# Attention scores as one fp32 matmul per tile, with q padded by zeros per head and the keys of two heads stacked

## The chip, the cores and the metric

The kernel runs on one core of a Trainium2 chip. The metric is the device time of one execution in microseconds (us); the time of a version is the median of several runs. A core has five engines that run side by side and wait for each other by semaphores: TensorE (PE, with its weight loads shown apart as PEld), VectorE (DVE), ScalarE (ACT), GpSimd (POOL) and SyncE (SP), which here only issues DMA transfers.

## The reference

Three stages follow each other. Only the first is touched by the change.

```python
# attention: 2 batches x 8 heads, 768 positions, 64 values per head
scores = scale * np.matmul(q, k.transpose(0, 1, 3, 2))
keep = is_sink | in_window            # 4 sink keys, the last 128 positions
scores = np.where(keep, scores, -1e9)
a = exp(scores - max) / (sum + 1e-9)
attn = np.matmul(a, v)
# x = attn as 1536 tokens x 512; a top-1 mixture of 8 experts (512 -> 1024 -> 512)
# then a dense pair of layers 512 -> 2048 -> 512 with a leaky relu
```

## The kernel before

The 16 heads are worked off one after the other, and each head in six tiles of 128 query positions. Because of the window and the sinks a tile needs only 128 (tile 0), 256 (tile 1) or 288 keys (tiles 2 to 5: 32 sinks, the block before and the own block). For a tile TensorE computes the scores, VectorE adds the mask and takes the row's maximum (L1110), ScalarE takes the exponential (L567), TensorE transposes the probabilities (L725), ScalarE copies four transposed blocks at a time (L575), and TensorE multiplies them with the values (L753, and L756 for the four sink blocks of a head, whose end is the end of the head). VectorE then divides by the sums (L1133).

TensorE works in one written order: transposes of tile t, scores of tile t+3, value products of earlier tiles, then small pieces of the routing. So the scores run three tiles ahead, the exponentials two, and everything an engine waits for holds up all that is behind it in its own order.

The scores are taken in a reduced fp32 form (fp32r), twice. q and k of a head are loaded twice each, into the upper and the lower 64 partitions (L271, L272). VectorE makes rounded copies of q and k (`q_high` L1033, `k_high` L1037), GpSimd the remainders (`split_low`, L408 for q and L412 for k); the stationary tile `q_st` holds rounded q above its remainder, and two matmuls (L717 against `k_hi`, L718 against `k_lo`) sum all four products. VectorE does this for head h+1 between the mask tiles 0, 1 and 2 of head h.

SyncE loads in a written order: q and k for head h+2, values for head h+1 once head h-1 is done (`load_v`, waits `head_done`), and now and then a piece of 1 MB of the expert weights (`load_piece`) and a store of finished tokens (`store_x`). ScalarE and GpSimd split one 512-wide chunk of those weights per head (L533, L456).

After head 15 come the routing (about 31 us, little work on many engines), the experts, and the dense layers. They are bound by TensorE and are not touched, except for semaphore counts.

Of the kernel before, what the change touches and what calls it, by code (L numbers as in the profile page):

```python
# [5 lines left out]
F32 = mybir.dt.float32  # L6
F32R = mybir.dt.float32r
# [21 lines left out]
VONES = DEN  # L29
# [5 lines left out]
VW = DEN + D  # L35
# [12 lines left out]
def attn_moe_mlp(nc, qT, kT, v, vs, n_sink, window, emb, tau, w1, w2, w_in, w_out, out):  # L48
# [3 lines left out]
    with ctx:  # L52
# [22 lines left out]
        q_raw = [s1(f"q_raw{i}", [P, S], F32) for i in range(2)]  # L75
        k_raw = [s1(f"k_raw{i}", [P, KC], F32) for i in range(2)]
        q_st = [s1(f"q_st{i}", [P, S], F32R) for i in range(2)]
        k_hi = [s1(f"k_hi{i}", [P, KC], F32R) for i in range(2)]
        k_lo = [s1(f"k_lo{i}", [P, KC], F32R) for i in range(2)]
        v_sb = [s1(f"v_sb{i}", [P, VW], F32) for i in range(2)]  # L80
# [14 lines left out]
        gp = p_head[1][:, :, :].rearrange("p t w -> p (t w)")[:, 0:S]  # L95
        mx = s1("mx", [P, 1], F32)
# [103 lines left out]
        raw0_in = [sem(f"raw0_in{i}") for i in range(4)]  # L200
        raw_in = [sem(f"raw_in{i}") for i in range(4)]
        hi_done, lo_done = sem("hi_done"), sem("lo_done")
# [10 lines left out]
            sem("placed_done"), sem("rows_done"), sem("x_stored"), sem("pads_stored"), sem("gate_stored"))  # L213
# [42 lines left out]
        def v_and_ones(h, j):  # L256

            return bass.AP(v_sb[h % 2], j * D, [[VW, P], [VONES - j * D, 2], [1, D]])

# [5 lines left out]
        def _(sp):  # L265
            sp.drain().then_inc(stored, DMA_AHEAD)

            def load_qk(h):
                s = h % 2
                for rows in (slice(0, D), slice(D, P)):  # L270
                    sp.dma_start(q_raw[s][rows, :], qT[h]).then_inc(qk_in[s], 16)  # L271
                    sp.dma_start(k_raw[s][rows, :], kT[h]).then_inc(qk_in[s], 16)  # L272

            def load_v(h):
                sp.dma_start(v_sb[h % 2][:, 0:DEN], v[h]).then_inc(v_in[h % 2], 16)
                sp.dma_start(v_blk[h % 2][:, 0:VB], vs[h]).then_inc(v_in[h % 2], 16)
# [12 lines left out]
            def store_x(m):  # L289
# [3 lines left out]
                sp.dma_start(dst, x_pair[m % 2][:, :, :]).then_inc(x_stored, 16)  # L293
# [7 lines left out]
            load_qk(0)  # L301
            sp.dma_start(scal[:, 0, :], n_sink.bitcast(I32).partition_broadcast(P)).then_inc(scal_in, 16)
            sp.dma_start(scal[:, 1, :], window.bitcast(I32).partition_broadcast(P)).then_inc(scal_in, 16)
            sp.dma_start(tau_f[:, :], tau.partition_broadcast(P)).then_inc(scal_in, 16)
            load_qk(1)
# [1218 lines left out]
```

## Time and profile before

| what | us |
|---|---|
| median of three runs | 712.55 |
| lowest and highest run | 711.53, 716.58 |
| the profiled execution | 706.73 |
| its span in the trace | 705.0 |
| PE busy in the span | 618.7 (88%) |
| DVE busy | 349.5 (50%) |
| ACT busy | 288.1 (41%) |
| POOL busy | 211.2 (30%) |

The trace begins with the first instruction and its span is 1.7 us shorter than the execution's time. Matmuls overlap in the array, so the share of a busy PE is not its share of peak; how long one matmul occupies the array is read from the distance of the starts of two that follow each other. "q1" of the DMA part is the queue that SyncE fills.

### The profile page before, as it was taken

The numbers are of one execution on the slowest core, as the hardware profiler recorded it, in microseconds if no ns is written. First come the engines' busy times: TensorE is split into PE (matmuls) and PEld (weight loads), VectorE is DVE, ScalarE is ACT, GpSimd is POOL, SyncE is SP. The second block draws the span as 40 slices with busy tenths as digits, with TensorE's granted clock in tenths as the row PEclk, the third lists the DMA queues.
The fourth block names the chain that finished last, engine by engine and source line by source line (L and its number), as shares of the span: only waits on it lengthen the run. The fifth ranks groups of instructions, "written<-read, shape, count | busy, mean of one in ns | idle before, by whom it ended". The sixth has DMA issues, their size and how long they took to land.

```text
span 705.0 us, 10356 instructions
## 1 busy us (share of the span) xinstructions
PE 618.7 (88%) x3122; PEld 513.4 (73%) x3123; DVE 349.5 (50%) x730; ACT 288.1 (41%) x556; POOL 211.2 (30%) x248
## 2 busy tenths in 40 slices
PE   0878968877559999999999948999999999999996
PEld 0767857766447887887787736888878888788885
DVE  4867858692729425485926454333342222322222
ACT  0555645544128335466726433333242222322222
POOL 5866756541027424365635440000000000000000
PEclk9999989888569999999999977999999999999999
DMA  8698876716318713573934446000030000100001
GB/s 190 186 272 179 176 188 156 196 41 105 83 31 288 255 54 110 203 277 133 354 123 159 160 136 251 1 1 0 1 106 14 0 0 0 60 0 0 0 0 60
DMA packets 39936, 80.12 MB, mean 114 GB/s; under 512 B 5272, under 2 KB 15512, under 8 KB 39392
## 3 DMA queue, kind: packets, MB, share of 16 engines
q1 hardware_dynamic: 37104, 70.55, 34.5%
q0 software_dynamic: 2800, 9.19, 3.9%
q8 instruction: 14, 0.23, 0.1%
q14 instruction: 18, 0.15, 0.1%
HBM read 68.71 MB, written 11.02 MB: 113 GB/s over the span
## 4 chain that ended last, share of the span: by engine, by line
PE 44%; issue 19%; DVE 9%; POOL 9%; POOLq 7%; DMA 6%; ACT 3%; DVEq 2%; SPq 1%; ACTq 0%
PE bank L923 13%; PE bank L924 13%; PE bank L925 13%; DMA k_raw<-in_kT 5%; POOL x_blk L467 2%; DVE k_hi L1037 2%; POOLq L481 2%; POOL loB L513 2%; POOL loA L513 2%; PE bank L753 1%; POOL k_lo L412 1%; POOLq L489 1%; PE bank L725 1%; DVE s_m L1110 1%; PE bank L981 1%
## 5 line engine op out<-in xcount | busy, mean ns | idle before, releaser
L1474 DVE TENSOR_TENSOR g_sb<-g_sb,bank 128x512 f32<-128x512 f32 x48 | 33.0, 687 | 144.4 <-ACT g_sb L681 144.4
L681 ACT ACTIVATE g_sb<-bank 128x512 f32<-128x512 f32 x48 | 28.7, 598 | 149.1 <-PE bank L925 149.1
L923 PE MATMUL bank<-yT_hi,hiA 128*128 128x512 f32 x192 | 75.6, 394 | 1.5 <-DVE yT_lo L1465 1.5
L923 PE MATMUL bank<-hiB,gT_hi 128*128 128x512 f32 x192 | 75.3, 392 | 0.5 <-DVE gT_lo L1476 0.3
L924 PE MATMUL bank<-yT_lo,hiA 128*128 128x512 f32 x192 | 75.4, 393 | 0.0
L925 PE MATMUL bank<-yT_hi,loA 128*128 128x512 f32 x192 | 75.2, 392 | 0.0
L924 PE MATMUL bank<-loB,gT_hi 128*128 128x512 f32 x192 | 74.7, 389 | 0.0
L925 PE MATMUL bank<-hiB,gT_lo 128*128 128x512 f32 x192 | 74.7, 389 | 0.0
L567 ACT ACTIVATE p_head<-s_m,nmax 128x288 f32<-128x288 f32 (+1 forms) x96 | 47.2, 505 | 63.0 <-DVE nmax L1110 62.6
L1414 DVE TENSOR_TENSOR loB<-raw,hiB 128x512 fp32r<-128x512 f32 x64 | 55.0, 895 | 24.9 <-ACT hiB L612 24.6
L725 PE MATMUL bank<-ident,p_head 128*128 128x128 f32 x176 | 41.9, 315 | 23.2 <-ACT p_head L567 21.6
L753 PE MATMUL bank<-v_sb,pT 128*128 128x128 f32 x352 | 59.7, 294 | 0.0
L717 PE MATMUL bank<-k_hi,q_st 128*128 128x288 f32 (+1 forms) x96 | 38.8, 405 | 17.7 <-issue 14.5
L753 PEld LDWEIGHTS bank<-v_sb,pT 128*128 128x128 f32 x352 | 52.9, 209 | 0.0
L1414 DVE TENSOR_TENSOR loA<-raw,hiA 128x512 fp32r<-128x512 f32 x48 | 43.8, 960 | 14.2 <-ACT hiA L612 13.9
L1476 DVE TENSOR_TENSOR gT_lo<-g_sb,gT_hi 128x512 fp32r<-128x512 f32 x48 | 33.2, 692 | 33.5 <-ACT gT_hi L684 33.5
L725 PEld LDWEIGHTS bank<-ident,p_head 128*128 128x128 f32 x176 | 23.0, 158 | 36.7 <-ACT p_head L567 34.9
L1110 DVE CUSTOM_DVE_ANT_0 s_m<-bank,mask 128x288 f32<-128x288 f32 (+1 forms) x96 | 38.6, 418 | 17.2 <-PE bank L718 16.4
L612 ACT ACTIVATE hiB<-raw 128x512 fp32r<-128x512 f32 x80 | 44.8, 621 | 5.2 <-issue 5.2
L684 ACT ACTIVATE gT_hi<-g_sb 128x512 fp32r<-128x512 f32 x48 | 30.3, 632 | 36.2 <-DVE g_sb L1474 36.2
L923 PEld LDWEIGHTS bank<-yT_hi,hiA 128*128 128x128 f32 x192 | 36.5, 190 | 9.6 <-issue 1.9
L923 PEld LDWEIGHTS bank<-hiB,gT_hi 128*128 128x128 f32 x192 | 36.0, 188 | 9.6 <-DVE gT_lo L1476 2.2
(227 smaller groups left out, 1366.3 us busy)
## 6 DMA issues: line engine op xcount, KB each, us to landing
raw<-in_w SPq DMA_DIRECT2D x32, 1024.0 KB, 6.3
k_raw<-in_kT SPq DMA_DIRECT2D x32, 224.0 KB, 4.8
q_raw<-in_qT SPq DMA_DIRECT2D x32, 192.0 KB, 4.4
raw<-in_w_in SPq DMA_DIRECT2D x4, 1024.0 KB, 4.9
raw<-in_w_out SPq DMA_DIRECT2D x4, 1024.0 KB, 9.0
v_sb<-in_v SPq DMA_DIRECT2D x16, 192.0 KB, 3.0
x_tokens<-x_pair SPq DMA_DIRECT2D x8, 384.0 KB, 7.1
y_in<-y_tokens SPq DMA_DIRECT2D x12, 256.0 KB, 4.0
```

What stands on the lines that cost most here:

```text
L567: act.activation(p_head[h % 2][:, i, 0:w], s_m[t % 3][:, 0:w], ACT.Exp, bias=nmax[:, t % 3:t % 3 + 1], scale=-1.0).then_inc(exp_done, 1)
L612: act.activation(hi_w[:, j * WCH:(j + 1) * WCH], raw[:, j * WCH:(j + 1) * WCH], ACT.Copy).then_inc(whi_done, 1)
L717: pe.matmul(s_ps[t % 3][:, 0:w], lhs, k_hi[s][:, c:c + w], start=True, stop=False)
L725: mm = pe.transpose(pT_ps[g % 2][:, b % 4 * P:(b % 4 + 1) * P], src, ident[:, :])
L753: mm = pe.matmul(x_and_den(h, i), lhs, v_and_ones(h, i - b % 2), start=(b == 0), stop=False, skip_group_check=True)
L923: pe.matmul(ps, lhs_hi, rhs_hi, start=first_, stop=False)
L924: pe.matmul(ps, lhs_hi, rhs_lo, start=False, stop=False)
L925: return pe.matmul(ps, lhs_lo, rhs_hi, start=False, stop=last_)
L1110: dve.tensor_tensor_reduce(s_m[t % 3][:, 0:w], s_ps[t % 3][:, 0:w], m[:, 0:w], -SCALE, 3.0e38, ALU.add, ALU.min, nmax[:, t % 3:t % 3 + 1]) ...
L1414: dve.tensor_tensor(lo_w[:, at], raw[:, at], hi_w[:, at].bitcast(F32), ALU.subtract).then_inc(signal, 1)
L1474: dve.tensor_tensor(g_sb[f % 2][:, :], g_sb[f % 2][:, :], g_ps[f % 2][:, :], ALU.max).then_inc(leaky_done, 1)
L1476: dve.tensor_tensor(gT_lo[f % 2][:, :], g_sb[f % 2][:, :], gT_hi[f % 2][:, :].bitcast(F32), ALU.subtract).then_inc(glo_done, 1)
```

## The change

Per pair of heads there is now one tile `kv` of 128 partitions: the keys of the even head stand in partitions 0 to 63, those of the odd head in 64 to 127, and behind them the values of both. `q_zp` holds q of the even head in the upper half and zeros in the lower, and q of the odd head in the lower half under zeros. One plain fp32 matmul per tile, `q_zp` times `kv`, gives the scores of one head, since the zeros cancel the other head's keys. The split of q and k on VectorE and GpSimd is gone, and so is the second load of q and k.

The loads of a pair (four pieces of q, one of the keys, two of the values) are issued at once, when the pair two before is done; there are two buffers for pairs. The expert weights of the first two experts come in pieces of 512 KB. The copy of the sink columns `p_sink` moves from VectorE to ScalarE, the rounding of the weight chunk on ScalarE moves from tile 0 to tile 5 of a head, the three scalars are loaded first, and the first table of ScalarE is loaded by an extra exponential.

```diff
-            def load_qk(h):
-                s = h % 2
-                for rows in (slice(0, D), slice(D, P)):
-                    sp.dma_start(q_raw[s][rows, :], qT[h]).then_inc(qk_in[s], 16)
-                    sp.dma_start(k_raw[s][rows, :], kT[h]).then_inc(qk_in[s], 16)
...
+            def load_qk(m):
+                for g in range(2):
+                    for cols in (slice(0, 512), slice(512, S)):
+                        sp.dma_start(q_zp[m % 2][g * D:(g + 1) * D, g, cols], qT[2 * m + g, :, cols]).then_inc(qk_in[m % 2], 16)
+                sp.dma_start(kv[m % 2][:, 0:1024], kv_in[m, :, 0:1024]).then_inc(qk_in[m % 2], 16)
+
+            def load_v(m):
+                for cols in (slice(1024, 1536), slice(1536, VONES)):
+                    sp.dma_start(kv[m % 2][:, cols], kv_in[m, :, cols]).then_inc(v_in[m % 2], 16)
...
-            for h in range(NH):
-                if h + 2 < NH:
-                    sp.wait_ge(lo_done, 2 * h + 2)
-                    load_qk(h + 2)
...
+            for h in range(1, NH):
+                sp.wait_ge(head_done, h)
+                if h % 2 == 0 and h < NH - 2:
+                    load_qk(h // 2 + 1)
+                    load_v(h // 2 + 1)
+                if h < NH - 1:
+                    load_sink_v(h + 1)
...
+                if h % 2 == 0 and h < NH - 2:
+                    load_half_piece(0, h // 2 + 1, raw0_in[h // 2 + 1])
                 if h >= 3 and h % 2 == 1:
                     store_x((h - 3) // 2)
...
+                    p = (h - 3) // 2
+                    sp.wait_ge(w0lo_done, 2 * p + 2)
+                    load_half_piece(1, p, raw_in[p // 2])
...
-            def split_low(h):
-                s = h % 2
-                pool.drain()
-                pool.wait_ge(hi_done, 2 * h + 1)
-                pool.tensor_tensor(q_st[s][D:P, :], q_raw[s][D:P, :], q_st[s][D:P, :].bitcast(F32),
-                                   ALU.subtract).then_inc(lo_done, 1)
...
+            act.wait_ge(mask_consts, 1)
+            act.activation(warm[:, :], warm[:, :], ACT.Exp)
...
-                if i == 0:
+                if i == 5:
                     weights_high_0(h)
...
+            def sinks_gathered(h):
+
+                act.wait_ge(exp_done, (h + 1) * QT)
+                if h > 0:
+                    act.wait_ge(tr_done, 3 * h)
+                act.activation(p_sink[:, :, :], p_head[h % 2][:, 2:QT, P:KW], ACT.Copy).then_inc(sinks_done, 1)
...
-                if i == 0:
-                    pe.wait_ge(lo_done, 2 * h + 2)
+                if i == 0 and h % 2 == 0:
+                    pe.wait_ge(qk_in[h // 2 % 2], (h // 4 + 1) * 80)
                 if t > 2:
                     pe.wait_ge(mask_done, t - 2)
-                lhs = q_st[s][:, i * P:(i + 1) * P]
-                pe.matmul(s_ps[t % 3][:, 0:w], lhs, k_hi[s][:, c:c + w], start=True, stop=False)
-                pe.matmul(s_ps[t % 3][:, 0:w], lhs, k_lo[s][:, c:c + w], start=False, stop=True).then_inc(qk_done, 1)
+                pe.matmul(s_ps[t % 3][:, 0:w], q_zp[h // 2 % 2][:, h % 2, i * P:(i + 1) * P],
+                          kv[h // 2 % 2][:, c:c + w], start=True, stop=True).then_inc(qk_done, 1)
...
-            q_high(0)
-            k_high(0)
+            for s in range(2):
+                dve.memset(q_zp[s][D:P, 0, :], 0.0)
+                dve.memset(q_zp[s][0:D, 1, :], 0.0)
+            dve.drain().then_inc(q_zeroed, 1)
             dve.wait_ge(mask_consts, 1)
...
-                if i == 0 and h + 1 < NH:
-                    q_high(h + 1)
-                if i == 1 and h + 1 < NH:
-                    k_high(h + 1)
```

TensorE's order in the middle of the attention, before: the rows are from the second head, where the scores of the third head's tiles 0 and 1 are taken; `bank` is PSUM, `p_head` the probabilities and `pT` their transposes.

```order
L725 MATMUL bank<-ident,p_head 128x128 x2
L717 MATMUL bank<-k_hi,q_st 128x128
L718 MATMUL bank<-k_lo,q_st 128x128
L753 MATMUL bank<-v_sb,pT 128x2x64
L756 MATMUL bank<-v_blk,pT 128x320
L725 MATMUL bank<-ident,p_head 128x128 x2
L717 MATMUL bank<-k_hi,q_st 128x256
L718 MATMUL bank<-k_lo,q_st 128x256
L753 MATMUL bank<-v_sb,pT 128x2x64 x2
```

The same place of the changed kernel, whose lines have other numbers (L741 is the transpose, L733 the scores, L770 and L774 the value products):

```order
L741 MATMUL bank<-ident,p_head 128x128 x2
L733 MATMUL bank<-kv,q_zp 128x128
L770 MATMUL bank<-kv,pT 128x2x64
L774 MATMUL bank<-v_blk,pT 128x320
L741 MATMUL bank<-ident,p_head 128x128 x2
L733 MATMUL bank<-kv,q_zp 128x256
L770 MATMUL bank<-kv,pT 128x2x64 x2
```

Two score instructions per tile became one; nothing else moved on TensorE.

SyncE's issues before, for one head in the first half of the attention: values and sink values of the next head, then q and k of the head after it.

```order
L275 DMA v_sb<-in_v 128x384
L276 DMA v_blk<-in_vs 128x256
L271 DMA q_raw<-in_qT 64x768
L272 DMA k_raw<-in_kT 64x896
L271 DMA q_raw<-in_qT 64x768
L272 DMA k_raw<-in_kT 64x896
```

SyncE's issues in the changed kernel over two heads: the pair's loads after an even head count, then the sink values and a weight piece; after the odd one sink values, a store and a weight piece.

```order
L270 DMA q_zp<-in_qT 64x512
L270 DMA q_zp<-in_qT 64x256
L270 DMA q_zp<-in_qT 64x512
L270 DMA q_zp<-in_qT 64x256
L271 DMA kv<-in_kv_in 128x1024
L275 DMA kv<-in_kv_in 128x512
L275 DMA kv<-in_kv_in 128x128
L280 DMA v_blk<-in_vs 128x256
L286 DMA raw<-in_w 128x1024
L280 DMA v_blk<-in_vs 128x256
L307 DMA x_tokens<-x_pair 128x6x128
L286 DMA raw<-in_w 128x1024
```

The loads of q and k moved from every head to every second one, where those of two heads stand together at the front.

## Rows read from the trace of the kernel before

**Rows 1.** Stretches: us, busy time per engine (x instructions), granted clock, DMA share, GB/s

```profile
core 0: us, PE busy (x) PEld busy (x) DVE busy (x) ACT busy (x) POOL busy (x), PEclk, DMA share, GB/s
16.90:31.60 14.70, 11.39 (x66) 10.05 (x67) 11.84 (x39) 8.46 (x18) 11.19 (x13) 1.00 0.66 203
31.60:170.80 139.20, 116.10 (x830) 103.76 (x829) 101.76 (x308) 76.90 (x168) 81.68 (x50) 0.90 0.72 165
202.50:705.00 502.50, 477.72 (x2160) 388.54 (x2160) 212.68 (x290) 197.95 (x354) 106.21 (x145) 0.98 0.28 97
```

**Rows 2.** Waits in 31.6 to 170.8: who for whom, total us, times, longest

```profile
ACT p_head L567 <- DVE nmax L1110: 55.2, 53, 6.8
PE bank L725 <- ACT p_head L567: 17.7, 14, 5.4
DVE q_st L1033 <- DMA k_raw<-in_kT: 11.5, 4, 6.3
```

**Rows 3.** TensorE's timeline, ends of heads 0, 8, 9, 14 and 15: start us, us

```profile
31.58 0.70 PE L756 MATMUL bank<-v_blk,pT 128*128 128x320 f32 x2
...
105.05 0.70 PE L756 MATMUL bank<-v_blk,pT 128*128 128x320 f32 x2
...
112.77 0.70 PE L756 MATMUL bank<-v_blk,pT 128*128 128x320 f32 x2
...
165.96 0.70 PE L756 MATMUL bank<-v_blk,pT 128*128 128x320 f32 x2
...
170.79 0.70 PE L756 MATMUL bank<-v_blk,pT 128*128 128x320 f32 x2
```

**Rows 4.** TensorE's timeline, one tile of 288 keys without a wait

```profile
109.63 0.38 PE L725 MATMUL bank<-ident,p_head 128*128 128x128 f32 x2
109.76 0.38 PE L717 MATMUL bank<-k_hi,q_st 128*128 128x288 f32 x1
109.98 0.29 PE L718 MATMUL bank<-k_lo,q_st 128*128 128x288 f32 x1
110.11 0.60 PE L753 MATMUL bank<-v_sb,pT 128*128 128x128 f32 x4
110.55 0.38 PE L725 MATMUL bank<-ident,p_head 128*128 128x128 f32 x2
```

**Rows 5.** The fp32 matmul over 320 columns: ns minimum, median, maximum

```profile
L756 PE MATMUL bank<-v_blk,pT x32: 432/435/741, 31.6 to 171.1; 128*128 128x320 f32 x32
```

**Rows 6.** Groups of instructions in 31.6 to 170.8: busy us, mean ns, idle before

```profile
L567 ACT ACTIVATE p_head<-s_m,nmax 128x288 f32<-128x288 f32 x57 | 29.5, 531 | 32.6 <-DVE nmax L1110 32.5
...
L1037 DVE CAST k_hi<-k_raw 128x896 fp32r<-128x896 f32 x13 | 22.1, 1703 | 0.0
```

**Rows 7.** Timeline of the start

```profile
0.96 0.59 SPq L271 DMA_DIRECT2D q_raw<-in_qT  x1
...
8.24 0.15 DVE L1044 CAST sink_f<-scal 128x1 f32<-128x1 uint32 x1
...
8.37 1.58 DVE L1046 CAST hi_f<-scal 128x2 f32<-128x2 int32 x1
...
10.10 2.07 DVE L1049 SCALAR_TENSOR_TENSOR sink_f<-hi_f,sink_f 128x1 f32<-128x1 f32 x1
...
13.14 0.15 DVE L1061 CAST flag<-flag_f 128x1 int32<-128x1 f32 x1
...
16.92 0.29 DVE L1110 CUSTOM_DVE_ANT_0 s_m<-bank,mask 128x128 f32<-128x128 f32 x1 [1.15 <-PE bank L718]
```

**Rows 8.** Chain that ended last, transfers of k: issue at us, us to landing

```profile
2.86 4.28 DMA k_raw<-in_kT
...
52.30 8.73 DMA k_raw<-in_kT
...
86.60 11.34 DMA k_raw<-in_kT
...
127.79 8.32 DMA k_raw<-in_kT
```

More of the change, by code:

```diff
@@ L74, in attn_moe_mlp @@
         s1 = lambda name, shape, dt: p1.enter_context(nc.sbuf_tensor(name, shape, dt))
[L75 to L80, printed above, removed]
+        q_zp = [s1(f"q_zp{i}", [P, 2, S], F32) for i in range(2)]
+        kv = [s1(f"kv{i}", [P, KVW], F32) for i in range(2)]
         v_blk = [s1(f"v_blk{i}", [P, VB + D], F32) for i in range(2)]
@@ L199, in attn_moe_mlp @@
         v_in = [sem("v_in0"), sem("v_in1")]
-        raw0_in = [sem(f"raw0_in{i}") for i in range(4)]
+        vs_in = [sem("vs_in0"), sem("vs_in1")]
+        raw0_in = [sem(f"raw0_in{i}") for i in range(8)]
         raw_in = [sem(f"raw_in{i}") for i in range(4)]
-        hi_done, lo_done = sem("hi_done"), sem("lo_done")
+        q_zeroed = sem("q_zeroed")
         qk_done, mask_done, exp_done = sem("qk_done"), sem("mask_done"), sem("exp_done")
@@ L432, in _ @@
             for h in range(NH):
-                if h + 1 < NH:
-                    split_low(h + 1)
                 if h == 0:
@@ L461, in _ @@
             pool.wait_ge(pads_stored, 16)
-            pool.wait_ge(x_stored, 16 * (NH // 2))
+            for parity in range(2):
+                pool.wait_ge(x_stored[parity], 16 * (NH // 4))
             pool.wait_ge(gate_stored, 16 * B)
@@ L864, in general_path @@
                         c = key_block(j)
-                        pe.matmul(s_ps[j // 3][:, at], lhs, k_hi[s][:, c:c + P], start=True, stop=False)
-                        mm = pe.matmul(s_ps[j // 3][:, at], lhs, k_lo[s][:, c:c + P], start=False, stop=True)
+                        mm = pe.matmul(s_ps[j // 3][:, at], q_zp[h // 2 % 2][:, h % 2, i * P:(i + 1) * P],
+                                       kv[h // 2 % 2][:, c:c + P], start=True, stop=True)
                     mm.then_inc(qk_done, 1)
@@ L1026, in _ @@
                 dve.drain().then_inc(s, AHEAD)
-            def q_high(h):
-                s = h % 2
-                dve.wait_ge(qk_in[s], (h // 2 + 1) * 64)
-                if h > 1:
-                    dve.wait_ge(qk_done, (h - 1) * QT)
-                dve.tensor_copy(q_st[s][:, :], q_raw[s][:, :]).then_inc(hi_done, 1)
-            def k_high(h):
-                s = h % 2
-                dve.tensor_copy(k_hi[s][:, :], k_raw[s][:, :]).then_inc(hi_done, 1)
-            q_high(0)
-            k_high(0)
+            for s in range(2):
+                dve.memset(q_zp[s][D:P, 0, :], 0.0)
+                dve.memset(q_zp[s][0:D, 1, :], 0.0)
+            dve.drain().then_inc(q_zeroed, 1)
             dve.wait_ge(mask_consts, 1)
```

108 lines of the change are left out of this document (53 added, 55 removed).

## The prediction

> **What bounds the kernel now.** I read the stretches first. From 202.5 us on TensorE is busy for 478 of 502 us at nearly full clock [rows 1]; nothing there is edited, so all gain or loss must come before. The attention takes 139.2 us between the ends of head 0 and head 15, that is 9.28 us per head [rows 1, 3], and in it no engine is full: TensorE 116, VectorE 102, POOL 82, ScalarE 77 us. It is bound by a ring of waits. The list of waits gives its links: ScalarE waits 55.2 us for the row maxima of VectorE, TensorE 17.7 us for ScalarE's exponentials, and VectorE itself 11.5 us in four pieces, the longest 6.3, for the loads of k [rows 2]. So what makes heads longer than they must be is on VectorE: copies of q and k stand in the order ahead of mask tiles, `k_high` takes 1.70 us each [rows 6], and when a load is late `q_high` stands and everything behind it too. A head without such trouble can be seen: heads 8 to 9 lie 112.77 - 105.05 = 7.72 us apart [rows 3]. In it TensorE goes from tile to tile without a wait: a tile of 288 keys takes 110.55 - 109.63 = 0.92 us [rows 4].
>
> **Scores on TensorE: costs.** The trace has no plain fp32 matmul of 288 columns, but its neighbour: the sink product over 320 columns runs as two records of 435 ns each [rows 5], and two of them span 0.70 us [rows 3], so the second starts 0.70 - 0.435 = 0.265 us after the first, and one such matmul occupies the array for 0.53 us. The four records of 128 columns in [rows 4] take 0.44 us, 0.11 each; both say 0.83 to 0.86 ns per column and record. So 288 columns cost 2 x 0.24 = 0.48 us, 256 cost 0.43, 128 cost 0.22. Before, the two fp32r matmuls of a 288 tile took from 109.76 to 110.11, that is 0.35 us [rows 4]. Four tiles a head make 4 x (0.48 - 0.35) = 0.52 us; by scale from 0.35 the 256 tile adds 0.43 - 0.31 = 0.12, and the 128 tile I take at nothing. Sum **+0.64 us per head**, 10 us over 16 heads, and I charge it in full, since TensorE is the limit of a calm head. The bounds: +0.3 if weight loads hide better, +0.9 if each new pair of records also waits some 0.06 us for its weights.
>
> What counts against the change stands in the Trainium skill, FP8 and Floating Point Precision, section TensorE Precision Notes: true fp32 takes four passes through the array. The measured 0.83 ns per column and record agrees: two records are four columns' time at 2.4 GHz. By pass counting alone, two fp32r matmuls would be two passes and the scores of a head would go from 1536 x 2 to 1536 x 4 column times, +1.28 us per head by an estimate from that page. The row decides for the smaller step, because two times 288 columns took 0.35 us and not 0.24.
>
> **VectorE and POOL: savings.** `q_high`, `k_high` and the copy of the sinks leave VectorE, `split_low` leaves POOL. With them goes what keeps a head from being calm. ScalarE gets one copy of 128 columns per head, at most the 0.53 us of a 288-column exponential [rows 6]; its 76.9 us over 139.2 are 5.1 per head [rows 1], so 5.7 of some 8 us, and I take it as hidden, at worst 0.5 us per head if it lands in front of an exponential that TensorE waits for. A calm head should then be 7.72 + 0.64 = 8.36 us. A little of the 7.72 is itself waiting for `k_high`; I take 8.2. Fourteen heads at 8.2 and the last, which has no scores left, at its present 170.79 - 165.96 = 4.8 us [rows 3] give 120 us. To that I add what will be left of waits: some 3 us at pair boundaries (below) and 2 us where VectorE does the routing of the first batch within heads 11 to 14. **125 us instead of 139.2: -14.** Ends: 112 (7.7 per head, no other waits) and 137 (8.7 per head and 10 us of waits).
>
> **Loads: where the wait can go.** A pair is asked for when the even head's predecessor is done and needed one head later, less the rest of that tile: about 8.2 - 1.2 = 7.0 us. In it 896 KB of q and k must land behind five issues. The only burst of that size onto an empty queue is the start: four issues from 0.96 us, 832 KB, the last issued at 2.86 and landed 4.28 later, so 6.2 us after the first [rows 7, 8]. Scaled to 896 KB that is 6.7 us: just in time. With work ahead in the queue the same transfers took 8.3 to 11.3 us from the last issue [rows 8]. The bytes per head of q, k, values and sink values fall from 1152 KB to 736, the second half of an odd head's time is without issues, and so I take half a microsecond at each of the six boundaries.
>
> **The start.** VectorE casts the scalars at 8.24 and has the flag at 13.29 [rows 7]. The scalars' three loads were behind four issues of 0.63 us each and are now first: -2.5. Two of VectorE's small operations last 1.58 and 2.07 us [rows 7] where their like last 0.15, while POOL splits q and k: without it, -3.3. The flag comes at about 7.5; the zeroing of `q_zp` (four writes of 768 columns) lies before, in the wait for the scalars. The first mask tile came 16.92 - 13.29 = 3.6 us after the flag, so now at 11.1; q and k land by about 2.6 + 6.7 = 9.3, before it. From there to the end of head 0 it took 14.7 us [rows 1]; `k_high` and late remainders fall out of it, but the fp32 scores run at the array's low clock at first, so I take 12.7. **Start: 5.5 + 2 = -7.5**, between -5 and -10. The early table load saves nothing: it lay under the wait for the masks.
>
> **Sum.** -7.5 - 14 = -21.5. The profiled execution took 706.73, its span 705.0; it would become 685.2. The median of the runs is 5.8 us higher; what those runs lose more has no row, and I leave it in: 712.55 - 21.5 = **691.0 us**.
>
> **Rivals.** *Late pairs (the side of slower).* There is one head's time for a whole pair, where before each head's load had its own. For each microsecond that q and k land later than 7.0 us after the first issue, TensorE stands still, since `scores` of the pair's first tile waits in its order, and six boundaries pay. The last of the five issues starts 2.6 us after the first; if it lands 4.3 later all is on time, and at 2.6 + x - 7.0 = 21.5 / 6, x = 8.0 us, the gain is gone. At the 11.34 of [rows 8] it is 6 x 6.9 = 42 us lost: 733. For it speak three of four rows above 8; against it, that in those a transfer of 1 MB or the values stood ahead in the queue, which are now behind q and k. *Four passes count in full.* If the scores cost +1.28 us per head in place of 0.64, the sum is -11.3: 701.3. Against it stands the 0.35 us of [rows 4]. This is the rule of the page named above, told as a price. *The ring stays.* The chain mask, exponential, transpose has latencies of its own; if it and ScalarE's longer list hold the head at 9.28 us, only the start is gained: 705. Against it: heads 8 to 9 at 7.72 with the same chain. *More.* If heads run at 7.7 without waits and the slower runs of before lost theirs to late loads too, -27 and some 6 more: about 677 or below.
>
> **How the numbers follow.** Chances: the forecast (679 to 700) 0.62; four passes 0.08; ring stays 0.08; late pairs 0.12, half of it near 712 and half above 720; more 0.10. The range leaves out the worse half of late pairs and half of the last case and more, 2 in 10: **677 to 706**. One per cent, 7 us, is about what a measurement can tell from no change. Faster by over 1% (below 705.4): forecast, four passes, more, and a third of ring stays: 0.83. Within: two thirds of ring stays and half of late pairs: 0.11. Slower: 0.06.
>
> **What the changed profile would show.** The first mask tile near 11 us and the end of head 0 near 24. Ends of heads 8.0 to 8.5 us apart; two score records of a 288 tile 0.24 us apart, with 1.05 to 1.1 us per tile. VectorE waiting for TensorE and no longer the reverse; TensorE's wait for k at every second head below 1 us. What would make me wrong: TensorE idle for some microseconds at each even head until `kv` lands, the low clock after such a gap, or exponentials that wait behind the copy of the sinks.

## The result

The changed kernel takes **683.08 us** (median of 4 runs, 681.97 to 684.82), the kernel before 712.04 beside it (707.27 to 716.58). The ratio is 0.9597, its 95% interval 0.955 to 0.9645: faster by four per cent. The prediction was 691.0 with 677 to 706. Executions that lie more than 1.5% above the fastest of their version, two each in two of the experiments below, are left out of its time.

The profiled execution of after took 683.07 us with a span of 681.4, that of before 706.73 with 705.0. The two traces put the difference here:

| stretch | before, us | after, us | difference | predicted |
|---|---|---|---|---|
| to the end of head 0 | 31.58 | 22.62 | -9.0 | -7.5 |
| end of head 0 to end of head 15 | 139.2 | 120.7 | -18.5 | -14 |
| all that follows | 534.2 | 538.1 | +3.9 | 0 |

The heads as one stretch of after, in the columns of [rows 1]:

```profile
core 0: us, PE busy (x) PEld busy (x) DVE busy (x) ACT busy (x) POOL busy (x), PEclk, DMA share, GB/s
22.60:143.30 120.70, 117.52 (x829) 102.11 (x828) 64.18 (x272) 81.66 (x183) 31.14 (x24) 1.00 0.65 158
```

TensorE is busy for 117.5 of 120.7 us; before it was 116.1 of 139.2 [rows 1]. VectorE fell from 102 to 64 us, POOL from 82 to 31, and the granted clock rose from 0.90 to 1.00.

The clock is a part of the gain of its own. Before, TensorE stood for up to 5.4 us at a time, and after the longer of these stops its clock was granted at the lower of its two levels (0.50, 1.2 GHz) for some microseconds. Such a stop, and four intervals between ends of heads (heads 3, 8, 9 and 11), from the trace of before:

```profile
99.58 0.69 PE L725 MATMUL bank<-ident,p_head 128*128 128x128 f32 x2 [5.42 <-ACT p_head L567]
```

```profile
48.91:58.23 9.32, 9.21 (x66) 8.71 (x64) 8.43 (x21) 5.39 (x11) 7.21 (x5) 0.82 1.11 185
90.38:105.05 14.67, 8.85 (x54) 7.86 (x53) 6.33 (x23) 5.65 (x12) 5.94 (x5) 0.77 0.82 192
105.05:112.77 7.72, 7.61 (x66) 7.11 (x64) 6.89 (x21) 5.13 (x12) 5.84 (x4) 1.00 0.61 153
123.27:133.25 9.98, 9.87 (x64) 8.94 (x64) 6.71 (x27) 6.62 (x14) 6.31 (x4) 0.75 0.78 200
```

Heads 3, 9 and 11 are alike in this: TensorE is busy for all but 0.11 us. Yet they take 9.32, 7.72 and 9.98 us, at a granted clock of 0.82, 1.00 and 0.75; in after all three take 8.79. An estimate from these columns: a mean of 0.90 over 139.2 us leaves out some 14 us of full clock, some 2 of them while TensorE stood. So some 12 of the 139.2 us are work at the lower clock that the stops brought on, and in after nothing of it is left.

The ring of waits of [rows 2] is gone too; in the same stretch of after the list of waits reads (who for whom, total us, times, longest):

```profile
DVE s_m L1118 <- PE bank L733: 48.9, 61, 1.4
ACT p_head L574 <- DVE nmax L1118: 31.9, 58, 1.9
...
PEld bank L733 <- DMA kv<-in_kv_in: 2.5, 4, 1.0
...
PE bank L733 <- DMA kv<-in_kv_in: 1.6, 3, 0.8
```

Before, the first of these stood at

```profile
DVE s_m L1110 <- PE bank L718: 13.6, 17, 4.0
```

VectorE now waits for the scores for 48.9 us in place of 13.6, while TensorE's 17.7 us for the exponentials [rows 2] are gone; the longest wait for a row maximum fell from 6.8 [rows 2] to 1.9 us. This is what an engine that bounds looks like: the others wait for it, in many short pieces. What is left of late loads is a wait for `kv` of at most 1 us.

TensorE's timeline of after, the ends of heads 0, 8, 9 and 15, which answer to [rows 3]:

```profile
22.62 0.70 PE L774 MATMUL bank<-v_blk,pT 128*128 128x320 f32 x2
...
87.60 0.70 PE L774 MATMUL bank<-v_blk,pT 128*128 128x320 f32 x2
...
96.39 0.43 PE L774 MATMUL bank<-v_blk,pT 128*128 128x320 f32 x1
...
143.32 0.70 PE L774 MATMUL bank<-v_blk,pT 128*128 128x320 f32 x2
```

Heads 8 to 9, the calm interval of before with 7.72 us, now take 96.39 - 87.60 = 8.79: this one became slower. One tile of 288 keys, which answers to [rows 4]:

```profile
67.77 0.38 PE L741 MATMUL bank<-ident,p_head 128*128 128x128 f32 x2
67.99 0.65 PE L733 MATMUL bank<-kv,q_zp 128*128 128x288 f32 x2
68.48 0.61 PE L770 MATMUL bank<-kv,pT 128*128 128x128 f32 x4
68.92 0.38 PE L741 MATMUL bank<-ident,p_head 128*128 128x128 f32 x2
```

The tile takes 1.15 us, before 0.92. The scores occupy 0.49 us, as forecast; but they start 0.22 us after the transposes, where the first of the two score products before started 0.13 after them.

The start of after, beside [rows 7]:

```profile
5.37 0.15 DVE L1052 CAST sink_f<-scal 128x1 f32<-128x1 uint32 x1 [0.19 <-issue]
...
5.50 0.68 DVE L1054 CAST hi_f<-scal 128x2 f32<-128x2 int32 x1
...
6.27 0.16 DVE L1057 SCALAR_TENSOR_TENSOR sink_f<-hi_f,sink_f 128x1 f32<-128x1 f32 x1
...
7.41 0.15 DVE L1069 CAST flag<-flag_f 128x1 int32<-128x1 f32 x1
...
11.21 0.29 DVE L1118 CUSTOM_DVE_ANT_0 s_m<-bank,mask 128x128 f32<-128x128 f32 x1 [1.17 <-PE bank L733]
```

The scalars are cast 2.87 us earlier, the small operation of 2.07 us lasts 0.16, and the first mask tile comes at 11.21.

In both traces TensorE's first rows are about twice as long as the later ones: before until some 25.7 us, after until some 13.4.

```profile
12.27 1.17 PE L733 MATMUL bank<-kv,q_zp 128*128 128x288 f32 x2
13.22 0.46 PE L741 MATMUL bank<-ident,p_head 128*128 128x128 f32 x2
```

From these scores to the next product it is 0.95 us, later 0.49. The column of the granted clock reads 1.00 throughout this stage of both, which is the upper of its two levels; why the rows are long there all the same is not shown.

### The profile page after: what moved, and what is told of

Read it like the earlier page. It is cut to its first block, busy times and chain, and to the rows that moved or that the text cites. A ratio compares the mean times of both kernels' runs of the same rounds, so it can differ in the third digit from the quotient of the medians.

```text
span 681.4 us, 10239 instructions
## 1 busy us (share of the span) xinstructions
PE 621.9 (91%) x3122; PEld 511.8 (75%) x3123; DVE 304.1 (45%) x686; ACT 293.0 (43%) x573; POOL 148.0 (22%) x217
## 4 chain that ended last, share of the span: by engine, by line
PE 53%; issue 20%; POOL 8%; POOLq 8%; DVE 4%; ACT 2%; DMA 2%; DVEq 1%; SPq 1%; ACTq 0%
PE bank L940 13%; PE bank L941 12%; PE bank L942 12%; PE bank L733 5%; PE bank L770 4%; PE bank L741 3%; POOL loB L518 3%; POOL x_blk L472 3%; POOLq L486 2%; POOLq L494 2%; POOL loA L518 2%; PE bank L793 2%; ACT p_head L574 1%; POOLq L498 1%; DMA y_in<-y_tokens 1%
## 5 line engine op out<-in xcount | busy, mean ns | idle before, releaser
L733 PE MATMUL bank<-kv,q_zp 128*128 128x288 f32 (+1 forms) x192 | 59.4, 394 | 10.4 <-DMA kv<-in_kv_in 10.4
L1118 DVE CUSTOM_DVE_ANT_0 s_m<-bank,mask 128x288 f32<-128x288 f32 (+1 forms) x96 | 40.2, 422 | 54.2 <-PE bank L733 53.5
L770 PEld LDWEIGHTS bank<-kv,pT 128*128 128x128 f32 x352 | 52.5, 191 | 7.1
L770 PE MATMUL bank<-kv,pT 128*128 128x128 f32 x352 | 54.3, 274 | 0.0
L941 PEld LDWEIGHTS bank<-yT_lo,hiA 128*128 128x128 f32 x192 | 36.7, 191 | 7.6
L942 PEld LDWEIGHTS bank<-yT_hi,loA 128*128 128x128 f32 x192 | 36.6, 191 | 7.7
```

Source lines behind the costliest of these rows:

```text
L733: pe.matmul(s_ps[t % 3][:, 0:w], q_zp[h // 2 % 2][:, h % 2, i * P:(i + 1) * P], kv[h // 2 % 2][:, c:c + w], start=True, stop=True).then_in ...
L770: mm = pe.matmul(x_and_den(h, i), lhs, v_and_ones(h, i - b % 2), start=(b == 0), stop=False, skip_group_check=True)
L941: pe.matmul(ps, lhs_hi, rhs_lo, start=False, stop=False)
L942: return pe.matmul(ps, lhs_lo, rhs_hi, start=False, stop=last_)
L1118: dve.tensor_tensor_reduce(s_m[t % 3][:, 0:w], s_ps[t % 3][:, 0:w], m[:, 0:w], -SCALE, 3.0e38, ALU.add, ALU.min, nmax[:, t % 3:t % 3 + 1]) ...
```

## The experiments

Theory A: the gain in the heads is the work of the split on VectorE and GpSimd. Theory B: it is the loads. Theory T: what remains is TensorE's own time, scores included. Times are medians, and "after" is the changed kernel with 683.08. Differences are to that time where nothing else is named.

### Is it the work of the split?

The changed kernel, with the casts and subtractions of the split done as before into scratch that nothing reads (`e1_split_back`):

```diff
+                     sp.wait_ge(d_done, 2 * h)
...
+                 pool.wait_ge(d_hi, 2 * h + 1)
+                 pool.tensor_tensor(d_q[D:P, :], q_zp[h // 2 % 2][D:P, s, :], d_q[D:P, :].bitcast(F32),
+                                    ALU.subtract).then_inc(d_done, 1)
+                 pool.wait_ge(d_hi, 2 * h + 2)
+                 pool.tensor_tensor(d_lo[:, :], kv[h // 2 % 2][:, 0:KC], d_k[:, :].bitcast(F32),
+                                    ALU.subtract).then_inc(d_done, 1)
...
+                 if i == 0 and h + 1 < NH:
+                     if h > 0:
+                         dve.wait_ge(d_done, 2 * h)
+                     dve.tensor_copy(d_q[:, :], q_zp[h // 2 % 2][:, h % 2, :]).then_inc(d_hi, 1)
+                 if i == 1 and h + 1 < NH:
+                     dve.tensor_copy(d_k[:, :], kv[h // 2 % 2][:, 0:KC]).then_inc(d_hi, 1)
```

> The changed kernel, with the old work on q and k put back beside it: at tile 0 and tile 1 of each head VectorE copies q and casts k of the same head into scratch, and GpSimd takes the two remainders; nobody but SyncE (before it loads a pair again) waits for the results, which are not used. Theory A (the gain within the heads came from taking this work out of VectorE's order): the casts take 0.7 and 1.7 us of VectorE per head as before, a mask tile behind them is up to 2 us late, and heads go from 8.3 to 9 us or more: 692 to 700 us in place of 683.1. Theory B (the gain came from fewer and earlier loads): under 3 us more, 683 to 686.

Measured: 698.6 us (697.11 to 699.02), +15.5. But the list of waits shows a stall of the experiment's own making:

```profile
DVE d_q L1301 <- POOL d_lo L451: 24.0, 11, 3.8
```

With a single scratch buffer VectorE waits 24 us for GpSimd's subtraction, which the kernel before, with two buffers, did not do. So the run was repeated with two buffers each and the subtraction in place (`e5_split_back_2buf`):

```diff
-                 pool.tensor_tensor(d_lo[:, :], kv[h // 2 % 2][:, 0:KC], d_k[:, :].bitcast(F32),
+                 pool.tensor_tensor(d_k[s][:, :], kv[h // 2 % 2][:, 0:KC], d_k[s][:, :].bitcast(F32),
...
-                         dve.wait_ge(d_done, 2 * h)
+                         dve.wait_ge(d_done, 2 * (h - 1))
```

> The first experiment again without its flaw: the scratch for the copies has two buffers, as the old kernel had, so that VectorE does not stand waiting for GpSimd's remainder (24 us in the first). What is left is the casts' own time on VectorE and GpSimd's work beside it. Theory A (VectorE's order and its contention with GpSimd): heads still get longer, 690 to 697 us. Theory A' (the added cost of the first experiment was that wait alone): within 3 us of 683.

Measured: 692.21 us (690.33 to 694.43; ratio to before 0.9692, 0.9648 to 0.9736), +9.1. From the end of head 0 at 24.06 to that of head 15 at 152.06 it takes 128.0 us, 7.3 more than after. Its stretch and its waits there:

```profile
24.06:152.06 128.00, 119.83 (x830) 103.30 (x829) 98.24 (x298) 80.39 (x183) 87.53 (x59) 0.99 0.65 149
```

```profile
ACT p_head L591 <- DVE nmax L1135: 42.1, 53, 4.2
```

VectorE and GpSimd are as full as before (98 and 88 us), and ScalarE waits for row maxima for up to 4.2 us again. So the split's work is on the path, as the prediction said, with 7.3 us in the heads and 1.4 in the start. It is not the whole of 18.5. Nor does it lengthen every head. Two stretches of this run, the six intervals up to head 8 and the one that ends with head 14:

```profile
40.14:90.14 50.00, 49.09 (x345) 42.65 (x344) 39.37 (x112) 33.26 (x72) 36.61 (x22) 1.00 0.77 171
126.56:139.49 12.93, 10.35 (x65) 8.95 (x64) 11.18 (x33) 7.33 (x19) 6.78 (x5) 0.87 0.46 99
```

The six intervals take 50.00 us, those of after (37.69 to 87.60) 49.91, though VectorE is busy for 39.4 in place of 23.6. The one interval of head 14, in which VectorE also does routing, holds 4.0 of the 7.3 us (12.93 against 8.96): TensorE stands for 2.57 us for an exponential, and the mean clock is 0.87. Ahead of that stop a small operation of VectorE is held up beside GpSimd's remainder of k:

```profile
125.06 2.08 DVE L1254 TENSOR_SCALAR slot_i<-pos_i 128x6 int32<-128x6 int32 x1
```

```profile
125.03 2.08 POOL L450 TENSOR_TENSOR d_k<-kv,d_k 128x896 fp32r<-128x896 f32 x1 [0.16 <-issue]
```

The same small operation of the routing lasts 0.16 us in after; here it ends with GpSimd's subtraction. So it was in the start of before: the small operations of 1.58 and 2.07 us [rows 7] ended at 9.95 and 12.17, GpSimd's two subtractions at 9.93 and 12.15. Another 2.0 us are longer waits of TensorE for `kv`, 3.6 in place of 1.6.

### Is it the bytes, or when the loads come?

The changed kernel with 416 KB more per head, loaded into scratch (`e2_bytes_back`):

```diff
+                     sp.dma_start(d_kv[:, h % 2 * 832:h % 2 * 832 + 832],
+                                  kv_in[h // 2 + 1, :, h % 2 * 832:h % 2 * 832 + 832]).then_inc(d_in[h % 2], 16)
```

> The changed kernel with the old bytes put back: after each head SyncE loads 416 KB of keys and values once more into scratch that nobody reads, right behind the pair's own loads, so that a head moves 1152 KB of q, k, values and sink values as it did before. Theory A (VectorE's order): under 3 us more, 683 to 686. Theory B (loads): a pair's loads wait behind the scratch bytes of the head ahead, TensorE stands at the pair boundaries, 690 to 700.

Measured: 684.33 us (683.32 to 687.22), +1.2, and the heads take 142.99 - 22.21 = 120.8 us, as in after. In the changed kernel's order the amount loaded is not what counts.

The changed kernel with the 512 KB piece of weights issued ahead of a pair's loads instead of behind them (`e4_piece_first`):

```diff
                 if h % 2 == 0 and h < NH - 2:
+                    load_half_piece(0, h // 2 + 1, raw0_in[h // 2 + 1])
                     load_qk(h // 2 + 1)
                     load_v(h // 2 + 1)
...
-                if h % 2 == 0 and h < NH - 2:
-                    load_half_piece(0, h // 2 + 1, raw0_in[h // 2 + 1])
```

> The changed kernel with one issue moved: at each even head the 512 KB of expert weights are asked for ahead of the pair's q, k and values and not behind them. If the pair's loads land just in time (theory T, 0.5 us of slack or less, as predicted), 512 KB at the some 200 GB/s of the start are 2.6 us more at six boundaries: 10 to 15 us more, 693 to 698. If they had 2 us and more to spare: under 4 us more, up to 687.

Measured: 688.12 us (686.56 to 692.26), +5.0, between the two expectations. TensorE's wait for the pair rose from 1.6 us to

```profile
PE bank L732 <- DMA kv<-in_kv_in: 7.1, 6, 1.6
```

at all six boundaries. The rival of late pairs is a real mechanism. In the changed kernel the loads are just in time, and their order in SyncE's queue is worth 5 us.

The kernel before without the split, with its own loads per head (`e9_no_split_padded`; it followed on a run shown further below). q is loaded once, over 64 rows of zeros, and `q_high`, `k_high` and `split_low` are gone:

```diff
+                sp.dma_start(q_raw[s][0:D, :], qT[h]).then_inc(qk_in[s], 16)
                 for rows in (slice(0, D), slice(D, P)):
-                    sp.dma_start(q_raw[s][rows, :], qT[h]).then_inc(qk_in[s], 16)
                     sp.dma_start(k_raw[s][rows, :], kT[h]).then_inc(qk_in[s], 16)
...
-                    sp.wait_ge(lo_done, 2 * h + 2)
+                    sp.wait_ge(qk_done, (h + 1) * QT)
                     load_qk(h + 2)
...
-                lhs = q_st[s][:, i * P:(i + 1) * P]
-                pe.matmul(s_ps[t % 3][:, 0:w], lhs, k_hi[s][:, c:c + w], start=True, stop=False)
-                pe.matmul(s_ps[t % 3][:, 0:w], lhs, k_lo[s][:, c:c + w], start=False, stop=True).then_inc(qk_done, 1)
+                pe.matmul(s_ps[t % 3][:, 0:w], q_raw[s][:, i * P:(i + 1) * P], k_raw[s][:, c:c + w],
+                          start=True, stop=True).then_inc(qk_done, 1)
...
+                dve.memset(q_raw[s][D:P, :], 0.0)
```

> The kernel before without the split, as in the run of the 64-row product, but q is loaded once and stands over 64 zero rows, so the fp32 product runs over all 128 rows; loads per head, start and buffers stay those of before. Theory R, the 64-row form was what made that run slow: scores of 288 columns about 0.49 us instead of 0.68, TensorE's rows at their short durations from the first heads on, no weight load that stands behind a score product; heads of 8.3 to 8.8 us, and 690 to 702 us in all. Rival, it was the loads per head or the missing join: the time stays above 740.

Measured: 710.25 us (706.04 to 714.08; ratio 0.9959, 0.9934 to 0.9984). Neither expectation: hardly any gain. The trace shows why. Its start, on SyncE, ScalarE and TensorE:

```profile
19.97 0.59 SPq L280 DMA_DIRECT2D raw<-in_w  x1
...
27.86 0.63 ACT L516 ACTIVATE hiA<-raw 128x512 fp32r<-128x512 f32 x1 [13.11 <-DMA raw<-in_w]
...
28.97 0.69 PE L708 MATMUL bank<-ident,p_head 128*128 128x128 f32 x2 [10.83 <-ACT p_head L550]
```

Without the split, q and k are only free once all scores of the head are done. SyncE stands in `load_qk(2)`, the first piece of weights behind it is issued at 19.97, ScalarE stands at the cast of that piece, and TensorE waits 10.83 us for the exponential behind the cast. Less this stop the time would be some 699.4, an estimate from that row. The change had moved this cast from step 0 of a head to step 5 and made the piece half as large; in the sum of the prediction these two edits had no price. In the heads (37.81 to 169.95) most intervals are those of the run with three buffers (below), 7.56 and 8.80 us in turn, but four are longer, up to 13.8, and there the wait is

```profile
PE bank L736 <- DMA v_blk<-in_vs: 8.1, 4, 3.4
```

for sink values that stand behind q and k, and in the early heads behind a piece of weights, in the queue. After two of these waits the clock is granted at 0.75 and 0.87 on the mean of an interval, some 5 us of full clock by the estimate used above. The waits of 8.4 us for loads (0.3 of them for k) and these 5 account for the 13.6 by which the heads take longer than with three buffers. So between the same two ends, heads 0 and 15, there are four numbers:

| | loads per head | joined loads |
|---|---|---|
| with the split's work | 139.2 (before) | 128.0 |
| without | 132.1 | 120.7 (after) |

Joined and reordered loads are worth 11.4 us where the split is away (132.1 to 120.7). This includes the buffers that become free late without the split, which is of the edit's making. The right column also holds the small edits that were not tried one by one, but the calm heads of this run, without them, are as long as with them. The split's work is worth 7.3 where loads are joined. 11.4 and 7.3 are together 18.7, the change's 18.5; the longer scores have no row of their own, since in before they fill time in which TensorE stood. Each number is one profiled execution, with the lower clock that followed its stops (missing clock by the same estimate: some 14 us in before, 5 without the split, 2 with the split's work put back, none in after), and the upper left one has the two fp32r products.

### Is TensorE the bound now?

The changed kernel with the scores of heads 1 to 15 over the first half of a tile's columns only; the other half of the scores is left out (`e3_half_scores`):

```diff
+                if h > 0:
+                    w = w // 2
```

> The changed kernel, whose scores from head 1 on are computed over the first half of their key columns only (the rest of the tile in PSUM is what an earlier tile left); everything else has its full size. It prices the fp32 scores. The tile of 288 keys then needs 0.24 us less of TensorE, a head 1.28 us less by the rows of 320 columns, 15 heads 19 us. If TensorE is now the bound of every head (theory T): 13 to 20 us less, 663 to 670. If the ring of mask, exponential and transpose holds the head at 8.3 us (theory R): less than 5 us gained, 678 to 683.

Measured: 678.68 us (670.15 to 680.02), only -4.4. By its number that is theory R, but the waits show another limit. The shorter heads ran into the loads: TensorE waited 8.2 us for `kv`, at 6 places, up to 2.1 us. So loads had to be taken out of the way first. Three buffers for a pair instead of two, the loads one pair further ahead (`e6_three_buffers`):

```diff
-        q_zp = [s1(f"q_zp{i}", [P, 2, S], F32) for i in range(2)]
-        kv = [s1(f"kv{i}", [P, KVW], F32) for i in range(2)]
+        q_zp = [s1(f"q_zp{i}", [P, 2, S], F32) for i in range(3)]
+        kv = [s1(f"kv{i}", [P, KVW], F32) for i in range(3)]
...
+            load_qk(2)
+            load_v(2)
...
-                if h % 2 == 0 and h < NH - 2:
-                    load_qk(h // 2 + 1)
-                    load_v(h // 2 + 1)
+                if h % 2 == 0 and h < NH - 4:
+                    load_qk(h // 2 + 2)
+                    load_v(h // 2 + 2)
...
+            pool.memset(q_zp[2][D:P, 0, :], 0.0)
+            pool.memset(q_zp[2][0:D, 1, :], 0.0)
```

> The changed kernel with three buffers for pairs in place of two, so that a pair is asked for one pair earlier; GpSimd zeroes the third. Heads that begin with a new pair took 0.2 to 1.2 us more than the shortest of them, 3.7 us together: if these are waits for the pair's loads, 3 to 4 us less, 679 to 680.5. If they have another cause, no change: 682.5 to 684.

Measured: 682.69 us (680.6 to 684.54). No wait for `kv` is left, the heads take 143.07 - 24.56 = 118.5, 2.2 less; the start is 1.9 longer. Of that 0.6 is the first mask tile, which comes at 11.83, with GpSimd's zeroing ahead of the constants. The other 1.3 lie in TensorE's rows of twice the length, which last until some 16.8 us and not 13.4; what prolongs them is not shown. With these buffers the half scores again, other half left out (`e7_three_half`):

```diff
-        kv = [s1(f"kv{i}", [P, KVW], F32) for i in range(2)]
+        kv = [s1(f"kv{i}", [P, KVW], F32) for i in range(3)]
...
+                if h > 0:
+                    w = w // 2
```

> Half-width scores from head 1 on, as in the experiment before, on top of three buffers (what is left out is the second half of each tile's score columns). There the shorter heads ran into the pair's loads: TensorE waited 8 us for them. If TensorE's time for the scores is on the path once the loads are out of the way (theory T): 12 to 19 us less than with three buffers alone, 661 to 668. If mask, exponential and transpose hold the head (theory R): under 6 us less, 674 to 680.

Measured: 667.83 us (664.03 to 669.32), 14.9 below the run with three buffers. Its heads:

```profile
23.84:128.59 104.75, 101.17 (x829) 92.16 (x828) 64.01 (x272) 79.34 (x183) 31.19 (x24) 1.00 0.69 170
```

104.75 against 118.5: theory T holds. Half of a head's scores is 1.3 us of TensorE, (4 x 0.49 + 0.43 + 0.22) / 2, and 13.75 / 15 = 0.92 of it came back per head on the mean. In the heads without waits it was 1.17, from 7.55 to 6.38 and from 8.80 to 7.63.

### Why the product runs over 128 rows

The kernel before without the split, its fp32 product over the 64 rows that hold q (`e8_no_split_alone`):

```diff
-                pe.matmul(s_ps[t % 3][:, 0:w], lhs, k_hi[s][:, c:c + w], start=True, stop=False)
-                pe.matmul(s_ps[t % 3][:, 0:w], lhs, k_lo[s][:, c:c + w], start=False, stop=True).then_inc(qk_done, 1)
+                pe.matmul(s_ps[t % 3][:, 0:w], q_raw[s][0:D, i * P:(i + 1) * P], k_raw[s][0:D, c:c + w],
+                          start=True, stop=True).then_inc(qk_done, 1)
```

> The kernel before with one part of the change alone: no split of q and k, one fp32 matmul per tile over the 64 partitions of q and k of the head. Loads, their bytes and order, the start's order, and the copy of the sinks on VectorE stay as before. Theory A (the split on VectorE and GpSimd made the heads long): heads fall to 8.3 to 8.6 us and the flag comes 3 us earlier, 692 to 699 us against 712. Theory B (pair loads and fewer bytes carry the gain): 706 to 712.

Measured: 753.5 us (two executions, 752.76 and 754.14), far above both. The run with 128 rows, above, is 43 us faster. To see the form alone, the changed kernel with only the head's own 64 rows in the product (`e10_unpadded`):

```diff
-                pe.matmul(s_ps[t % 3][:, 0:w], q_zp[h // 2 % 2][:, h % 2, i * P:(i + 1) * P],
-                          kv[h // 2 % 2][:, c:c + w], start=True, stop=True).then_inc(qk_done, 1)
+                g = h % 2
+                pe.matmul(s_ps[t % 3][:, 0:w], q_zp[h // 2 % 2][g * D:(g + 1) * D, g, i * P:(i + 1) * P],
+                          kv[h // 2 % 2][g * D:(g + 1) * D, c:c + w], start=True, stop=True).then_inc(qk_done, 1)
```

> The changed kernel with one edit: the score product runs over the 64 rows of the head alone, not over 128 with zeros. Theory R, the 64-row form costs by itself: long TensorE rows in the first heads and some 0.2 us more per tile of 288 after that, together +40 to +75 us, 725 to 760 in all. Rival, padding is only a convenience: within 3 us of the changed kernel.

Measured: 734.8 us (two executions, 731.01 and 738.54), +51.7, of which the tens alone are read. The form costs by itself. TensorE's timeline of this run, scores and the next product at 30 us and at 101 us:

```profile
30.56 1.33 PE L734 MATMUL bank<-kv,q_zp 64*128 64x288 f32 x2
31.81 1.22 PE L771 MATMUL bank<-kv,pT 128*128 128x128 f32 x4
...
101.03 0.75 PE L734 MATMUL bank<-kv,q_zp 64*128 64x288 f32 x2
101.71 0.71 PE L771 MATMUL bank<-kv,pT 128*128 128x128 f32 x4
```

Two things are in it. The stage in which every row of TensorE lasts nearly twice as long, over at some 13.4 us in after, goes on here until about 53 us; the column of the granted clock shows 1.00 in it, and the interval to head 1 is 17.37 us. From head 2 on durations are short, but the scores take 0.68 us where 0.49 stood, a whole tile of 288 keys 1.54 (111.86 to 113.40) where 1.15 stood, and heads 9.9 and 11.1 where 7.55 and 8.8 stood. TensorE's weight loads wait there for nothing that the profile names:

```profile
PEld bank L771 <- issue: 24.3, 65, 0.4
PEld bank L734 <- issue: 11.7, 70, 0.2
```

### The start, and a version with both

The changed kernel with the scalars' loads behind those of the first pair (`e11_scalars_after`):

```diff
+            load_qk(0)
             sp.dma_start(scal[:, 0, :], n_sink.bitcast(I32).partition_broadcast(P)).then_inc(scal_in, 16)
             sp.dma_start(scal[:, 1, :], window.bitcast(I32).partition_broadcast(P)).then_inc(scal_in, 16)
             sp.dma_start(tau_f[:, :], tau.partition_broadcast(P)).then_inc(scal_in, 16)
-            load_qk(0)
```

> The changed kernel with the three loads of the scalars issued behind the five loads of the first pair, as they stood behind q and k before. Theory, the chain scalars, flag, masks sets the start: scalars 2.5 to 3.1 us later, first mask tile near 13.8 instead of 11.2, end of head 0 near 25.2, time +2.5 (685.6). Rival, q and k land last anyway (the first scores waited for kv at 8.8) and the zeroing in VectorE fills the gap: the time stays within 0.7 us.

Measured: 687.01 us (685.6 to 689.5), +3.9. VectorE's cast and first mask tile:

```profile
9.70 0.15 DVE L1052 CAST sink_f<-scal 128x1 f32<-128x1 uint32 x1 [4.52 <-DMA tau_f<-in_tau]
...
15.07 0.29 DVE L1118 CUSTOM_DVE_ANT_0 s_m<-bank,mask 128x128 f32<-128x128 f32 x1 [1.17 <-PE bank L733]
```

The mask tile is 3.86 us later, and the median rose by as much, more than the 2.5 that were expected. The chain scalars, flag, masks sets the start. In the profiled execution the end of head 0 is 5.2 us later (27.79); the other 1.3 lie again in TensorE's rows of twice the length, which last until some 20.5 us.

Three buffers, the third zeroed after the constants (`e12_three_late_zero`):

```diff
             pool.drain().then_inc(pool_consts, 1)
+            pool.memset(q_zp[2][D:P, 0, :], 0.0)
+            pool.memset(q_zp[2][0:D, 1, :], 0.0)
+            pool.drain().then_inc(q2_zeroed, 1)
...
+                if i == 0 and h == 4:
+                    pe.wait_ge(q2_zeroed, 1)
```

> Three buffers for the pairs as in the earlier run, but GpSimd zeroes the third one after it has released the constants, so the start should be that of the changed kernel. Theory: end of head 0 near 22.8 (24.6 with the early zeroing), fourteen even and odd intervals of 7.6 and 8.8 us, 118.5 us to the end of head 15: 680.7 in all, 2.2 us less than the changed kernel. Rival, the third pair's loads in the first microseconds or the zeroing beside VectorE's masks cost as much as they save: 682.5 to 684.

Measured: 681.5 us (679.22 to 683.52; ratio 0.9556, 0.9527 to 0.9584). The first mask tile comes at 11.26, as in after. The end of head 0 comes at 23.54, 0.9 later, and the rows of twice the length last until some 15.2 us here. The heads take 118.5 us in intervals of 7.55 and 8.80. The lowest median of all complete kernels, but its interval overlaps that of after, so by time the two can't be told apart; the 2.2 us in the heads are seen in the rows.

Not tried one by one: the copy of the sink columns on ScalarE, the later cast and smaller pieces of weights, and the early table load.

## Why the prediction was right

The direction and the mechanism held, and the sum came out 8 us too high. By its steps:

- **Scores, +0.64 us per head: too small.** The same interval, heads 8 to 9, went from 7.72 to 8.79: +1.07. The step that failed is the cost before, "from 109.76 to 110.11, that is 0.35 us". The first of those two products starts before the transposes' array time is over: they start at 109.63 [rows 4], and two of them take 0.22 (67.77 to 67.99 in the tile of after). So 0.09 of the 0.35 lay on the transposes, and the fp32r scores cost 0.26. Then 0.49 - 0.26 = 0.23 per tile of 288, which is the 1.15 - 0.92 of the rows. What stands in the Trainium skill, FP8 and Floating Point Precision, section TensorE Precision Notes, four passes for true fp32, agrees with that: 0.12 us per pass of 288 columns, two passes before. It was weighed against a row that was read wrongly; by the page's counting 1.28, measured 1.07 (0.23 scaled to the columns of all six tiles would be 1.23). The rival "four passes" was right in its mechanism and wrong in its total.
- **A calm head at 8.2: right, by luck.** The average of fourteen intervals is (138.50 - 22.62) / 14 = 8.28. But heads are of two kinds. The odd ones hold two groups of routing products (`enT,xT`, 0.59 us each), and 8 to 9 is one of them. Without waits odd heads take 8.80 and even ones 7.55 (the run with three buffers). The 7.72 was the longer kind, taken for all; an even head of before would be 7.55 - 1.07 = 6.48 without waits, an estimate (the shortest that was measured is 7.34, with waits), and the mean of both 7.10. That made the forecast too slow by 0.62 per head, and the scores made it too fast by 0.43: two errors of opposite sign and near each other in size.
- **Pair boundaries, 3 us: right.** Against the run with three buffers, after loses 2.2 us in all; TensorE's wait for `kv` stays below 1 us each. "Just in time" held, as the run with the weights in front showed.
- **VectorE and POOL as the cause: half right.** The split's work is worth 7.3 of 18.5 us, and 4.0 of them in one head; in the six intervals up to head 8 the copies cost VectorE time but no head is longer. "What makes heads longer than they must be is on VectorE" holds only where a load is late or the routing falls in the same head. The larger part, some 11, came with the loads. The prediction had the row, VectorE's 11.5 us for late k [rows 2], but counted the loads only as a risk and let them pass as part of "what keeps a head from being calm". The clock of 0.90 that stands in [rows 1] for this stretch got no term either; its some 12 us are within the 14 only because the calm head was taken from a stretch at 1.00.
- **The ring stays, late pairs: neither came.** Heads do not stand at 9.28, though mask, exponential and transpose have their latencies as before; and the pairs land in time, with little to spare.
- **Start, -7.5: measured -9.0.** The first mask tile stood at 11.21 (11.1 forecast). The scalars' place was sized at 2.5 us and is worth 3.9. From the mask tile to the end of head 0 it took 11.4 us, 12.7 forecast. TensorE's rows of twice the length ended 2.2 us after the first mask tile, in before 8.8. The sum itself was 0.3 short, since 16.92 - 11.1 is 5.8 and not 5.5.
- **What follows the attention, 0.** Between the two profiles it grew by 3.9 us, without an edit there. The twelve kernels above have the same code there, and in their profiled executions it took from 534.35 to 539.4. Beside that, 534.2 and 538.1 are no difference that can be put down to the change; what makes the scatter stays open.
- **The step to the median.** The 5.8 us by which the runs of before stood above their profiled one were carried over. They were not there: after ran 683.07 in the profile and 683.08 in the median. Runs of before spread over 9 us, those of after over 3. That the rest of before's runs were lost to late loads, as the rival "more" had it, fits, but no row of those runs was seen. That rival's price does not follow from its terms: 712.55 - 27 - 6 is 679.5, and with the start's 7.5 it is 672, not 677.

The profiled executions differ by 23.7 us, forecast 21.5; the medians by 29.0. So most of the 8 us between 691.0 and 683.1 is the step to the median (5.8), the rest the start and the heads less the scatter behind them.

## What to carry to other kernels

Before the tile of one head is taken as the calm one, look whether the heads are all alike; and when an instruction's start overlaps the one before it, measure from the end of that one's array time, not from the start of its record. The new order of the loads paid more here than the arithmetic that made it possible, and 416 KB more per head behind them cost nothing that can be told from noise: what counted is what stands ahead in the queue and which engine stands in order behind it. A stop of TensorE costs more than its own length where the granted clock falls after it, so read the clock of the stretch that follows. An operation taken away can also have been a buffer; without the split, q and k became free a head later, and a cast of weights at the wrong step then stopped TensorE for 10.8 us.

## What the runs showed of the hardware that was not expected

An fp32 product over 64 rows of the array is dearer than one over 128 with half of them zeros. In this kernel 0.68 us stood for 0.49 between the scores and the next product, and the stage at the start in which every TensorE row has about twice its duration, which ended at some 13.4 us in after, went on until about 53 us in one run and about 83 in the other. The Trainium skill, TensorE: Matmul & The Clock Gate, section Why this matters for your kernels, says that a single product over 32 rows takes as long as one over 128. That is said of a product by itself. In the runs here products over 64 rows alternate with full ones, and there the measured tile is longer. Which part of it is the weight loads that start late ("issue" above), which the array itself and which the change from one form to the other was not separated; no run here had products over 64 rows alone.
